# A first mixture of experts that begins with two early units, and tables built in pieces

**Profile.** How to read it: one execution, slowest core, us unless ns; L and a number is a source line. 1 busy time by engine, 2 the same in 40 slices (tenths; PEclk the granted TensorE clock), 3 DMA queues, 4 the chain that set the end, 5 groups by cost and what they waited for, 6 DMA issues and landing times.

```text
span 1219.6 us, 26951 instructions
## 1 busy us (share of the span) xinstructions
PE 1127.2 (92%) x8405; PEld 1093.0 (90%) x8406; DVE 664.5 (54%) x1951; ACT 456.6 (37%) x864; POOL 467.3 (38%) x584
## 2 busy tenths in 40 slices
PE   5888888947999999999997999999999999999996
PEld 5777777837999999999997999999999999999996
DVE  4565455546777677767874544444444444444444
ACT  2423232304444444535533333333333333333333
POOL 5465454561534344243432422233333222332224
PEclk9778787777999999999998999999999999999998
DMA  6644444134443242243224311111111111111110
GB/s 153 173 125 134 117 127 118 53 94 132 115 122 97 80 116 81 86 120 106 60 70 127 101 40 44 42 40 40 40 40 43 42 41 40 40 40 40 42 45 21
DMA packets 85360, 97.16 MB, mean 80 GB/s; under 512 B 26706, under 2 KB 76198, under 8 KB 85330
## 3 DMA queue, kind: packets, MB, share of 16 engines
q1 hardware_dynamic: 69290, 67.91, 21.3%
q0 software_dynamic: 15072, 28.47, 7.3%
q10 hardware_dynamic: 968, 0.43, 0.1%
HBM read 64.59 MB, written 33.96 MB: 81 GB/s over the span
## 4 chain that ended last, share of the span: by engine, by line
PE 80%; issue 5%; another core or an unknown queue 5%; DVE 5%; ACT 2%; SPq 2%; DMA 1%; POOL 0%; ACTq 0%; POOLq 0%; DVEq 0%
PE banks L1137 35%; PE banks L1150 22%; PE banks L1146 10%; PE banks L533 2%; DVE valid L1325 1%; PE banks L531 1%; PE banks L1129 1%; PE banks L1127 1%; PE banks L1126 1%; PE banks L241 1%; PE banks L558 1%; DMA ahead<-buckets 1%; PE banks L545 1%; PE banks L546 1%
## 5 line engine op out<-in xcount | busy, mean ns | idle before, releaser
L1137 PE MATMUL banks<-xt,w_up 128*128 128x256 f32 x3600 | 453.8, 284 | 13.2 <-issue 12.9
L1137 PEld LDWEIGHTS banks<-xt,w_up 128*128 128x128 f32 x3600 | 449.2, 191 | 14.3 <-issue 14.2
L1150 PE MATMUL banks<-w_dn,hid_hi 128*128 128x384 f32 (+1 forms) x1440 | 440.1, 368 | 2.5 <-DVE hid_lo L1383 2.5
L1260 ACT ACTIVATE hid_hi<-banks 128x512 fp32r<-128x512 f32 x360 | 213.8, 598 | 512.4 <-PE banks L1137 450.2
L1146 PE MATMUL banks<-w_dn,hid_lo 128*128 128x192 f32 (+1 forms) x1440 | 358.5, 257 | 0.0
L1383 DVE SCALAR_TENSOR_TENSOR hid_lo<-banks,hid_hi 128x512 fp32r<-128x512 f32 x360 | 244.7, 690 | 192.1 <-ACT hid_hi L1260 159.9
L1150 PEld LDWEIGHTS banks<-w_dn,hid_hi 128*128 128x128 f32 x1440 | 273.0, 190 | 4.2 <-issue 2.6
L1146 PEld LDWEIGHTS banks<-w_dn,hid_lo 128*128 128x128 f32 x1440 | 276.5, 193 | 0.0
L351 POOL DMA_INDIRECT out<-y_both,idx x114 | 112.3, 985 | 237.9 <-DVE y_both L1377 207.2
L1057 POOL TENSOR_TENSOR split<-ahead,split 128x256 fp32r<-128x256 f32 x91 | 62.3, 685 | 283.7 <-ACT split L1249 283.7
L505 POOL DMA_INDIRECT buckets<-rows,idx x128 | 120.9, 945 | 119.0 <-DVE idx L827 84.6
(11 more groups left out here) (208 smaller groups left out, 1221.5 us busy)
## 6 DMA issues: line engine op xcount, KB each, us to landing
ahead<-buckets SPq DMA_DIRECT2D x92, 202.0 KB
x_in<-in_x SPq DMA_DIRECT2D x16, 672.0 KB
stage<-in_w SPq DMA_DIRECT2D x11, 768.0 KB
kept<-buckets SPq DMA_DIRECT2D x33, 202.0 KB
stage<-in_w SPq DMA_DIRECT2D x11, 512.0 KB
stage<-in_w SPq DMA_DIRECT2D x22, 256.0 KB
w_turned<-in_w_t SPq DMA_DIRECT2D x8, 512.0 KB
buckets<-empty SPq DMA_DIRECT2D x18, 202.0 KB
```

The source lines that it names most:

```text
L1137: mm = nc.tensor.matmul(o, w_up[:, slot, w, f * P:(f + 1) * P], xt[:, a * UNIT:(a + 1) * UNIT], start=(m == 0), stop=(m == len(terms) - 1))
L1150: mm = nc.tensor.matmul(p_y[:, t, 0:2 * COLS], hid_hi[:, f, c], w_dn[:, slot, f, :, 0:COLS], start=(f == 0), stop=(f == FT - 1))
L1260: nc.scalar.activation(hid_hi[:, 2 * b:2 * b + 2, :], p_h[:, b % HB, :].rearrange("p (f c) -> p f c", f=2), ACT.Relu).then_inc(hi_done, 1)
```

**Old kernel.**

| what | value |
|---|---|
| median of three runs | 1220.79 us |
| profiled execution, its span | 1221.44 us, 1219.6 us |
| TensorE busy (products) | 1127.2 us, 92% |
| VectorE, ScalarE, GpSimd busy | 664.5, 456.6, 467.3 us |
| hidden blocks (4 to a unit) | 360 |
| tails: eight transfers issued | 20.37 us from 260.82 |
| tables' wide part on VectorE | 282.04 to 284.95 us |

**Reference program.**

```python
attn_out = _attn_ref(**attn_kwargs)      # x (4, 3584, 192), 8 heads, causal window of 7 taps
x = attn_out.reshape(B * S, D)           # 14336 rows of 192
x = _moe_ref(x=x, **moe_kwargs)
return _moe2_ref(x=x, **moe2_kwargs)

# _moe_ref: N, D, E, F = 14336, 192, 8, 1024
do_compute = x @ w_skip > 0              # the other rows pass through
logits = xc @ w_gate
e_idx = np.argmax(logits, axis=1)        # gate_w: the softmax at e_idx
for e in range(E):
    h = np.maximum(xc[mask] @ w1[e], 0.0)
    y[mask] = gate_w[mask, None] * (h @ w2[e])
out[do_compute] = xc + y
# _moe2_ref: all rows, logits = x @ w_gate + modality_bias[modality_id], no skip, no residual
```

**Patch.** The first mixture gets two early units instead of one. The rows of the second are loaded before the tails are written, and VectorE splits them in place of GpSimd. The tables are computed in pieces: the segments' before the hidden blocks of the first early unit (with a semaphore of their own), the wide ones after that unit. TensorE does the ranks behind the last down step in early units, and the second early unit has its transposes ahead of down step 6. The next weights are asked for ahead of the rows of the unit behind.

```diff
--- before.py
+++ after.py
@@ -48,7 +48,7 @@
     x_flat = x.rearrange("b s d -> (b s) d")
     LINE = KP + TP
     taps_line = nc.dram_tensor("taps_line", [HEADS, LINE], F32)
-    EARLY = (1, 2)
+    EARLY = (2, 2)
     SPARE = CL * CAP
     buckets = nc.dram_tensor("buckets", [SPARE + max(EARLY) * UNIT, ROW], F32).ap()
 
@@ -154,6 +154,7 @@
 
         consts = sem("consts")
         tables_done = [sem(f"tables_done{i}") for i in range(2)]
+        segs_known = [sem(f"segs_known{i}") for i in range(2)]
         scattered = [sem(f"scattered{i}") for i in range(4)]
         split_done_of = [sem(f"split_done_{i}") for i in range(2)]
         sent_done_of = [sem(f"sent_done_{i}") for i in range(2)]
@@ -314,7 +315,7 @@
             link(nc.vector.tensor_tensor(units, whole, has, ALU.max))
             link(nc.vector.tensor_tensor_scan(firsts[:, 1:E + 1], units, zeros8[:, :], 0.0, ALU.add, ALU.add))
 
-        def table_units(dve, layer):
+        def table_segs(dve, layer):
 
             def link(ins):
                 table_link(dve, layer, ins)
@@ -337,14 +338,33 @@
             nc.vector.tensor_scalar(seg_w[layer][:, :], tabf[:, 11, :], float(layer * E), float(CL - 1), ALU.add, ALU.min)
             with nc.allow_low_precision(reason="small whole numbers, added in float32"):
                 link(nc.vector.tensor_reduce(tabf[:, 10, :], seg_t[:, 1, :, :], AX.X, ALU.add))
-            nc.vector.tensor_scalar(seg_start[layer][:, :], tabf[:, 10, :], float(EARLY[layer]), None, ALU.add)
+            nc.vector.tensor_scalar(seg_start[layer][:, :], tabf[:, 10, :], float(EARLY[layer]), None, ALU.add).then_inc(segs_known[layer], 1)
+
+        def table_steps(dve, layer):
+
+            def link(ins):
+                table_link(dve, layer, ins)
+
+            step_all = tabf[:, 3, 0:E + 1]
             wide = [1, MAXU, E + 1]
             unit_w = unit_no[:, :].unsqueeze(2).to_broadcast(wide)
             link(nc.vector.tensor_tensor(unit_t[:, :, :], unit_w, firsts.unsqueeze(1).to_broadcast(wide), ALU.is_ge))
             link(nc.vector.tensor_tensor(unit_t[:, :, :], unit_t[:, :, :], step_all.unsqueeze(1).to_broadcast(wide), ALU.mult))
+
+        def table_rows(dve, layer):
+
+            def link(ins):
+                table_link(dve, layer, ins)
+
             link(nc.vector.tensor_reduce(unit_s[:, 0, :], unit_t[:, :, :], AX.X, ALU.add))
             link(nc.vector.scalar_tensor_tensor(unit_s[:, 1, :], unit_no[:, :], float(UNIT), unit_s[:, 0, :], ALU.mult, ALU.add))
             nc.vector.tensor_copy(unit_row[layer][:, EARLY[layer]:], unit_s[:, 1, :]).then_inc(tables_done[layer], 1)
+
+        def table_units(dve, layer):
+
+            table_segs(dve, layer)
+            table_steps(dve, layer)
+            table_rows(dve, layer)
 
         def store_rows(pool, place, src, to, sent):
             for t in range(SUBS):
@@ -1011,11 +1031,15 @@
                         sp.wait_ge(scattered[k], 16 * TG * (B if k < 2 else B - 1))
                     sp.dma_start(ahead[:, :, :], rows_at(at, 0)).then_inc(ahead_loaded, 16)
                     keep(rows_at(at, 0))
+                    sp.wait_ge(split_done, 1)
+                    sp.dma_start(ahead[:, :, :], rows_at(at, UNIT)).then_inc(ahead_loaded, 16)
                     write_tails(sp, 0, range(E), tails_sp)
+                    sp.wait_ge(y_read, 2)
+                    keep(rows_at(at, UNIT))
                     sp.wait_ge(tails_sp, 16 * E)
                     for k in range(GB):
                         sp.wait_ge(scattered[k], 16 * TG * B)
-                    sp.wait_ge(split_done, 1)
+                    sp.wait_ge(split_done, 2)
                     sp.dma_start(ahead[:, :, :], rows_at(follows, 0)).then_inc(ahead_loaded, 16)
                 else:
                     sp.wait_ge(tails_sp, 16 * (E // 2))
@@ -1023,19 +1047,20 @@
                     for k in range(GB):
                         sp.wait_ge(scattered[k], 16 * TG * B)
                     sp.dma_start(ahead[:, :, :], buckets[0:UNIT, :].rearrange("(p s) c -> p s c", p=P)).then_inc(ahead_loaded, 16)
-                sp.wait_ge(tables_done[layer], 1)
+                sp.wait_ge(segs_known[layer], 1)
                 pairs, before_it = counts(sp)
                 segs = sp.value_load(n_segs[layer][0:1, 0:1], min_val=2, max_val=E)
+                if not last:
+                    sp.wait_ge(w_hi, HI_PIECES)
+                    sp.wait_ge(w_lo, LO_PIECES)
+                    sp.wait_ge(w_lo2, LO2_PIECES)
+                    load_weights(sp, sp.value_load(seg_w[layer][0:1, 1:2], min_val=0, max_val=CL - 1))
+                sp.wait_ge(tables_done[layer], 1)
                 if last:
                     load_weights(sp, sp.value_load(seg_w[layer][0:1, 1:2], min_val=0, max_val=CL - 1))
                 src = rows_of(EARLY[layer] + 1)
                 sp.wait_ge(split_done, EARLY[layer] + 1)
                 sp.dma_start(ahead[:, :, :], src).then_inc(ahead_loaded, 16)
-                if not last:
-                    sp.wait_ge(w_hi, HI_PIECES)
-                    sp.wait_ge(w_lo, LO_PIECES)
-                    sp.wait_ge(w_lo2, LO2_PIECES)
-                    load_weights(sp, sp.value_load(seg_w[layer][0:1, 1:2], min_val=0, max_val=CL - 1))
                 with sp.Fori(0, pairs) as j:
                     for slot in range(2):
                         k = j * 2 + slot
@@ -1090,14 +1115,15 @@
                         pool.wait_ge(y_read, g + 2)
                         store_rows(pool, idx1, y_out, out, sent_done)
                 elif EARLY[0]:
-                    split_rows(1)
                     send(0)
                     split_rows(2)
+                    send(1)
+                    split_rows(3)
                 else:
                     split_rows(0)
                     pool.wait_ge(tables_done[0], 1)
                     split_rows(1)
-                pool.wait_ge(tables_done[layer], 1)
+                pool.wait_ge(segs_known[layer], 1)
                 pairs, before_it = counts(pool)
                 segments(pool, pairs, before_it, unit)
                 if last:
@@ -1165,7 +1191,7 @@
                     if not last:
                         pe.wait_ge(fold_put, n + 1)
 
-                def early_unit(g, slot, rows_there):
+                def early_unit(g, slot, rows_there, turn=FT // 2):
 
                     for f in range(FT):
                         if f % 2 == 0 and f // 2 >= HB:
@@ -1179,11 +1205,11 @@
                     for f in range(FT):
                         if f % 2 == 0:
                             pe.wait_ge(lo_done, g * NB + (f // 2 + 1))
-                        if f == FT // 2:
+                        if f == turn:
                             rows_there()
                             transpose(g + 1, waits=False)
                         down(f, slot)
-                        if not last and f == 6:
+                        if not last and f == FT - 1:
                             r_ranks(g, g + 2)
 
                 def unit(g, n, k, slot, first):
@@ -1224,11 +1250,13 @@
                     begin(0)
                     pe.wait_ge(xt_read, 1)
                     early_unit(0, 0, lambda: pe.wait_ge(split_done, 2))
+                    pe.wait_ge(xt_read, 2)
+                    early_unit(1, 0, lambda: pe.wait_ge(split_done, 3), turn=FT - 2)
                 else:
                     pe.wait_ge(scattered[GB - 1], 16 * TG * B)
                     for _ in range(FILL_IN):
                         nc.tensor.matmul(p_h[:, 0, :], ones[:, :], ones[:, :].unsqueeze(1).to_broadcast([P, 4, P]), start=True, stop=True)
-                pe.wait_ge(tables_done[layer], 1)
+                pe.wait_ge(segs_known[layer], 1)
                 pairs, before_it = counts(pe)
                 if not EARLY[layer]:
                     transpose(0)
@@ -1287,15 +1315,20 @@
                 elif EARLY[0]:
                     rows_hi(0)
                     read_xt(0)
+                    rows_hi(1)
                     hidden(0)
-                    rows_hi(1)
                     read_xt(1)
                     r_copy(0)
                     r_exp(0)
+                    hidden(1)
                     rows_hi(2)
+                    read_xt(2)
+                    r_copy(1)
+                    r_exp(1)
+                    rows_hi(3)
                 else:
                     rows_hi(0)
-                act.wait_ge(tables_done[layer], 1)
+                act.wait_ge(segs_known[layer], 1)
                 pairs, before_it = counts(act)
                 if not EARLY[layer]:
                     read_xt(0)
@@ -1426,15 +1459,23 @@
                     nc.vector.memset(valid[:, :], 0.0).then_inc(y_read, 1)
                     split_rows(0)
                     table_counts(dve, 0)
+                    split_rows(1)
+                    table_segs(dve, 0)
                     for b in range(NB):
                         hidden(0, b)
-                    table_units(dve, 0)
```

(9 more changed lines are left out.)

**Outcome.** Slower: a run takes 0.64% more time than it did.

The changed kernel took 1225.51 us (median of 13 executions, 1222.16 to 1231.44), the kernel before 1217.62 us beside it (13 executions, 1214.98 to 1221.56). The ratio is 1.0064, with a 95% interval of 1.0046 to 1.0081, or 7.8 us of 1217.62. The profiled execution took 1226.74 us, its span is 1225.0 us against 1219.6 us before.

The account below looks back on a forecast made before the run. TensorE bounds the kernel, with gaps around the change. Third unit at 301.5 plus 19.4 us gives 320.9 against 315.16, about 5.7 us later, perhaps half a microsecond more for the clock: 1227 us, range 1220 to 1233.

Parts of the forecast that it names:

- The main cause: Expert 0's segment keeps one unit, covering 10.3 us of the 19.4 us until the next weights; TensorE stalls some 9 us.
- The gain, first half: After the first early unit's first four down steps, TensorE's wait for the next unit's split rows goes: 4.2 us off.
- The term for the segment tables: Segment tables now stand before the first hidden blocks on VectorE, giving back 1 to 2 us.
- The gain, second half: After some give-back, the third unit begins at about 301.5 us instead of 302.97.
- the wide tables and the late ranks: Wide tables before the second early unit's hidden blocks, ranks behind the last down step: some time given back, no size each.
- The weights' time: From a segment's start until GpSimd has put the next expert's folded columns: 19.4 us, ready at 312.04 after 292.67 us.
- The forecast stall: TensorE stalls some 9 us behind the segment's only unit, before the next expert's weights, where two units hid it.
- The clock behind the wait: After the long idle stretch on TensorE, a low clock may add half a microsecond.
- The strongest rival: Reordered transfers shorten the first unit's slow up products by up to 8 us, giving 1219 us; no own chance, faster 0.09.
- too few rows for two early units: Expert 0 under 512 rows when asked, both early units empty, near 1240 us; called unlikely, no number given.

Follow-up runs that it names:

- the other four experiments: Against the kernel before: one early unit, 1.0003; two early units with GpSimd's weights before sends, 1.0026, wide tables before routing, 1.0048, or earlier transposes, 1223.37 against 1220.33 us.

**Why the prediction was right in its outcome, and where its steps were off.**

The forecast was 1227 us, about 6 us slower; measured were 1225.51 against 1217.62 us, a ratio of 1.0064 (1.0046 to 1.0081).

- **The main cause was named and is shown.** The first expert has three units of 256 rows. With two of them early, its segment, the loop over its remaining units, keeps one. The next expert's weights are split within a segment's first unit and are complete 20.76 us after it began, while the unit's own work on TensorE ends after some 12 us; TensorE stands still for 9.06 us, until GpSimd has put the folded gate columns. Before, a second unit of the same segment filled that time. The step from the third unit to the fourth grew by 8.80 us, by far the largest loss: TensorE stood still for 9.06 us in it where it had been 1.7 us before, and the third unit's up products were 1.6 us slower. With one early unit again, all else but the wide tables' place as changed, the kernel ran at a ratio of 1.0003 (0.9988 to 1.0019) and the wait was absent. With two early units and GpSimd's part of the weights done 4.23 us sooner, the wait was 4.82 us and the ratio 1.0026 (1.0012 to 1.0039). The same order in the kernel before gave 0.9981 (0.9961 to 1.0001), so the ratio owes a part to the order; the shorter wait is seen by itself.

- **The gain, first half.** The prediction took off the 4.2 us that TensorE waited for split rows and gave 1 to 2 us back for the segment tables, which VectorE now computes ahead of the first hidden blocks. The second unit came 5.48 us sooner. The term for the segment tables was mis-sized: from the first up to the first down product it took 15.86 us against 15.60, and 15.20 us with one early unit and the tables still ahead, so no cost of theirs can be told from the spread. The removed wait was worth more than itself, because the second half of the down products ran faster too: their step was 0.55 us for a pair of products before and 0.30 us after from 282.60 on. TensorE's granted clock was at its lower level, 0.50 (1.2 GHz), from 283.4 us through the 4.21 us wait to 291.6 us before; after, TensorE worked without a gap from 276.41 us, and the clock was at 1.00 (2.4 GHz) from 283 us on.

- **The gain, second half.** The third unit was put at 301.5 us; from the same first product it would be 263.16 + 38.37 = 301.53 us. That agreement is luck: the second unit gained more than forecast, and the step from second to third grew by 4.04 us, for which the prediction had named the wide tables and the late ranks without a price. The wide tables made TensorE wait 1.15 us for hidden blocks; with them ahead of the first routing that wait was gone, and the third unit began 12.96 us behind the second, not 14.34. The late ranks began with no gap ahead of them. Another 2.63 us is TensorE's way into the loop over segments, a term that the prediction did not have. It appears to begin only when ScalarE has read the last transposes: with those at down step 4 in place of 6 the gap was 1.45 us, and in all four executions with two early units the third began 3.10 us after that read.

- **The weights' time.** The prediction took 19.4 us from a segment's start to its successor's weights; it was 20.76 us. The third unit's up products took 6.55 us at a granted clock of 0.74, in place of the 5.05 us at 1.00 of the unit that the 19.4 us were read from. With the earlier transposes these products took 5.07 us at 1.00, and the weights 19.67 us. This is the term that put the fourth unit at 59.36 us behind the first, where the forecast implied 320.9 - 263.16 = 57.7 us. The forecast stall of some 9 us met the measured 9.06 us all the same, since both its terms were too small by about as much: the weights by 1.4 us, with 0.23 us more until TensorE began, and the unit that covers them by 1.6 us (11.93 us of work against the 10.3 us allowed).

- **The clock behind the wait.** Half a microsecond was allowed for it; the fourth unit's up products took 6.66 us at a granted clock of 0.73, and 6.53 us at 0.74 before, so they were 0.13 us longer. The extra cost of the clock lay in the unit ahead of the wait.

- **The strongest rival** was a shorter slow stretch in the first unit, by up to 8 us. It did not come (15.86 against 15.60 us). That the first expert had too few rows for two early units did not come either: the hidden blocks number 360 as before.

**What to carry to other kernels.**

Work pulled out of a loop over segments shortens the segment it is taken from. Before doing it, compare what a segment still has (here 10 to 12 us of TensorE) with what is prepared behind its first unit (here 20.76 us for the next weights, the last 6.4 us of it sends and splits in a row on GpSimd). If the segment no longer covers that, either pull the preparation out as well or put it ahead of work that nobody waits for: doing the splits before the sends gave 4.2 us of 9.1 back. Look at the seam as well: a loop that an engine can enter only after a wait needs that wait passed early. With the last transposes two down steps sooner, the next segment began 3.56 us sooner by the trace of one execution.

**What was not expected of the hardware.**

The way into a loop with bounds from registers took 3.10 us from ScalarE's last read of the transposes, the last event that TensorE waits for there, to TensorE's next product, in all four executions with two early units. In the kernel before the same span was 3.22 us (289.45 to 292.67 us), but down products filled it, so it only bounds the way in. The Trainium skill, "Runtime: NRT & Kernel Launch", section "Instruction fetch mechanics", says that a taken branch to a page not held makes the sequencer, which hands an engine its instructions, fetch that page first. Whether that or the register loads take the 3.10 us, no run here shows.

The first unit's slow stretch, while tails are written and rows scattered, was 10.46 us in the control and 15.20 to 15.86 us in the changed kernel, the one before it and the other four experiments (the control is the kernel before with GpSimd's weights ahead of its sends, an order that begins only behind this stretch). In the control it bought nothing: TensorE then waited 6.27 us for the next rows, which come behind the tails, and the second unit began 29.16 us behind the first, as before (29.51). With two early units the second no longer waits for the tails, so a short stretch should bring it forward; no execution here had both. What makes the stretch slow was left open.
